# Unit 1's values in two signalled halves over four banks, an earlier copy of round 0's fifth product, and two unused products instead of three

## The edit

In `values(1)` the results of pair 0 stay in banks 6 and 7, those of pair 1 go to banks 2 and 3, and a new semaphore `half_out` is signalled behind pair 0. `sum_up(1)` waits for `half_out` first and for `local_out` only ahead of pair 1. TensorE waits for `atp_copied` to be 2 ahead of `values(1)` (the wait stood already ahead of `pooled_values(1)`). The unused products become two instead of three and write bank 4 instead of bank 3. On ScalarE `copy_m5(0)` moves from behind the first two `t_highs` of the last tile to directly behind `copy_tile`.

```diff
--- before.py
+++ after.py
@@ -79,7 +79,7 @@
 
 BANKS = {0: (0, 1, 4, 0, 0), 1: (2, 3, 4, 2, 6)}
 V_BANKS = (6, 7)
-POOLED_OUT1 = 5
+POOLED_OUT1, OUT1 = 5, 2
 LATER_BANKS = (6, 7, 6, 6, 6)
 
 UNIT_AT = ((2, -1), (3, 6), (4, F_BLOCKS), (5, F_BLOCKS + 7))
@@ -201,6 +201,7 @@
         turned, pooled_turned = semaphore("turned"), semaphore("pooled_turned")
         at_copied, atp_copied, up_copied = semaphore("at_copied"), semaphore("atp_copied"), semaphore("up_copied")
         local_out, pooled_out = semaphore("local_out"), semaphore("pooled_out")
+        half_out = semaphore("half_out")
         x_summed, x_hi, x_lo = semaphore("x_summed"), semaphore("x_hi"), semaphore("x_lo")
 
         w_hi_done, w_lo_pool, w_lo_dve = semaphore("w_hi_done"), semaphore("w_lo_pool"), semaphore("w_lo_dve")
@@ -381,6 +382,12 @@
         def out_view(unit):
             first = banks_of(unit)[4]
             return banks[:, first:first + 2, 0:8 * WIN].rearrange("p r (g q) -> p r g q", q=WIN)
+
+        def out_of(unit, b):
+
+            if (unit, b) == (1, 1):
+                return banks[:, OUT1:OUT1 + 2, 0:HP * WIN].rearrange("p r (g q) -> p r g q", q=WIN)
+            return out_view(unit)[:, :, b * HP:(b + 1) * HP, :]
 
         def pooled_out_view(unit):
 
@@ -648,9 +655,11 @@
                 for b, h, par, r in product(range(WINS // 2), range(HP), range(2), range(2)):
                     keys = slice(SLOT_KEYS * r, SLOT_KEYS * r + KEYS)
                     row = 32 * h + QS * par
-                    mm = e.matmul(out_view(unit)[64 * par:64 * par + 64, r, b * HP + h, :],
+                    mm = e.matmul(out_of(unit, b)[64 * par:64 * par + 64, r, h, :],
                                   v[keys, b, P * h + 64 * par:P * h + 64 * par + 64],
                                   at_buf[keys, b, :, row:row + QS], start=True, stop=True)
+                    if unit == 1 and (b, h, par, r) == (0, HP - 1, 1, 1):
+                        mm.then_inc(half_out, 1)
                 mm.then_inc(local_out, 1)
 
             def wait_split(block):
@@ -818,10 +827,12 @@
             e.wait_ge(at_copied, 2)
             pooled_values(1)
             e.wait_ge(ld_v1, 32)
+
+            e.wait_ge(atp_copied, 2)
             values(1)
 
-            for i in range(3):
-                e.matmul(banks[:, 3, :], ident, work0["a_loc"][:, 0:512], start=True, stop=True)
+            for i in range(2):
+                e.matmul(banks[:, 4, :], ident, work0["a_loc"][:, 0:512], start=True, stop=True)
 
 
             for n in range(MLP_STEPS):
@@ -1089,8 +1100,8 @@
 
             copy_m1(0)
             copy_tile(TILES - 1)
+            copy_m5(0)
             t_highs(TILES - 1, 0, 2)
-            copy_m5(0)
             t_highs(TILES - 1, 2, 2)
             make_c11(0)
             b_highs(TILES - 1)
@@ -1172,7 +1183,11 @@
                 e.tensor_tensor(x[:, b, LO], x_full[:, b, LO], x[:, b, HI].bitcast(F32), ALU.subtract).then_inc(x_lo, 1)
 
             def sum_up(unit):
-                e.wait_ge(local_out, unit + 1)
+                if unit == 1:
+
+                    e.wait_ge(half_out, 1)
+                else:
+                    e.wait_ge(local_out, unit + 1)
                 e.wait_ge(up_copied, unit + 1)
                 if unit == 3:
 
@@ -1182,10 +1197,12 @@
                 each = WIN // FACTOR
                 for pair in range(WINS // 2):
                     b = UNIT // XB * unit + pair
+                    if (unit, pair) == (1, 1):
+                        e.wait_ge(local_out, 2)
                     for r in range(2):
                         up = work_of(unit)["up"][:, :, each * (2 * pair + r):each * (2 * pair + r + 1)]
                         dst = x_full[:, b, LO, :, WIN * r:WIN * (r + 1)].rearrange("p h (s t) -> p h s t", t=FACTOR)
-                        src = out_view(unit)[:, r, pair * HP:(pair + 1) * HP, :].rearrange("p h (s t) -> p h s t", t=FACTOR)
+                        src = out_of(unit, pair)[:, r, :, :].rearrange("p h (s t) -> p h s t", t=FACTOR)
                         e.tensor_tensor(dst, src, bcast_last(up, FACTOR), ALU.add).then_inc(x_summed, 1)
             def split_low(block):
                 c, fb = block
```

## The program it belongs to

```python
# attention (B=2, H=8, S=576, D=64), factor 4
def sm_attn(qq, kk, vv):
    s = scale * np.matmul(qq, kk.transpose(0, 1, 3, 2))
    a = np.exp(s - np.max(s, axis=-1, keepdims=True))
    a = a / (np.sum(a, axis=-1, keepdims=True) + 1e-09)
    return np.matmul(a, vv)
q_d, k_d, v_d = (t.reshape(B, H, S // 4, 4, D).mean(axis=3) for t in (q, k, v))
out_up = np.repeat(sm_attn(q_d, k_d, v_d), 4, axis=2)
# local attention: the same softmax on q, k, v, masked to |i - j| < 4
out = out_up + out_local                      # -> x of 1152 tokens x 512

# MLP: 512 -> 2048 -> 512
r = np.maximum(x @ w_in, 0.0)
x = (s * (r * r) + b) @ w_out

# 4 experts: 512 -> 1024 -> 512, all of them on every token
p = domain_probs / (domain_probs.sum(-1, keepdims=True) + 1e-09)
for e in range(4):
    out += p[:, e:e + 1] * (np.maximum(x @ w1[e], 0.0) @ w2[e])
```

## Baseline

| what | before |
|---|---|
| median of 3 runs | 634.76 us |
| the profiled execution's own time | 633.86 us |
| its span in the profile | 632.1 us |
| TensorE matmul busy | 617.6 us (98%) |
| VectorE, ScalarE, GpSimd busy | 281.4, 236.4, 243.3 us |
| share of TensorE in the chain that ended last | 96% |
| granted TensorE clock, mean | 0.999 |

### One profiled run, no edit

The page is one execution under the profiler, slowest core; times in us unless marked ns, Lnnn a source line. Parts: engine busy times, 40 slices in busy tenths (PEclk is TensorE's granted clock), DMA queues, the critical chain, the costliest instruction groups (busy, mean ns, idle before and its releaser), DMA issues.

```text
span 632.1 us, 11294 instructions
## 1 busy us (share of the span) xinstructions
PE 617.6 (98%) x4754; PEld 573.6 (91%) x4754; DVE 281.4 (45%) x477; ACT 236.4 (37%) x443; POOL 243.3 (38%) x210
## 2 busy tenths in 40 slices
PE   4999999999999999999999999999999999999997
PEld 3699999999999999999888999888999888999886
DVE  7465663534354233656332356332455332455332
ACT  4765563334334324445221244320344420344220
POOL 5575460010004315775720185620286610384000
PEclk9999999999999999999999999999999999999999
DMA  9794310100000014001000410100420000300111
GB/s 299 269 324 152 77 58 1 52 31 2 1 1 1 1 33 167 34 35 34 33 1 0 167 51 18 35 0 5 163 67 1 34 1 20 147 34 2 51 50 50
DMA packets 9206, 39.53 MB, mean 63 GB/s; under 512 B 1196, under 2 KB 1324, under 8 KB 7604
## 3 DMA queue, kind: packets, MB, share of 16 engines
q1 hardware_dynamic: 9012, 38.70, 17.9%
q10 hardware_dynamic: 144, 0.12, 0.1%
HBM read 36.45 MB, written 2.36 MB: 61 GB/s over the span
## 4 chain that ended last, share of the span: by engine, by line
PE 96%; DVE 2%; ACT 1%; DMA 1%; issue 1%; SPq 0%; DVEq 0%; ACTq 0%
PE banks L789 31%; PE banks L712 28%; PE banks L679 15%; PE banks L699 15%; PE banks L588 1%; PE banks L639 1%; PE banks L651 1%; PE banks L601 1%; PE banks L617 1%; DMA q_in<-q_dram 1%; PE banks L824 0%; PE banks L610 0%; PE banks L626 0%; PE banks L671 0%; PE banks L584 0%
## 5 line engine op out<-in xcount | busy, mean ns | idle before, releaser
L712 PE MATMUL banks<-t_form,a_form 128*128 128x288 f32 x768 | 117.7, 295 | 0.0
L789 PE MATMUL banks<-w_hi,eg_hi 128*128 128x512 f32 x288 | 112.1, 389 | 0.0
L789 PE MATMUL banks<-w_hi,eg_lo 128*128 128x512 f32 x288 | 112.1, 389 | 0.0
L789 PE MATMUL banks<-w_lo,eg_hi 128*128 128x512 f32 x288 | 112.0, 389 | 0.0
L712 PEld LDWEIGHTS banks<-t_form,a_form 128*128 128x128 f32 x768 | 107.3, 188 | 0.0
L679 PE MATMUL banks<-x,w_hi 128*128 128x384 f32 x376 | 98.1, 342 | 0.2 <-DVE g_lo L1290 0.2
L712 PE MATMUL banks<-b_form,a_form 128*128 128x288 f32 x576 | 92.1, 295 | 0.7 <-ACT m_sum L1004 0.7
L712 PEld LDWEIGHTS banks<-b_form,a_form 128*128 128x128 f32 x576 | 81.8, 188 | 1.2 <-ACT m_sum L1004 0.9
L1023 ACT ACTIVATE eg_hi<-h 128x1024 fp32r<-128x1024 f32 x36 | 38.2, 1061 | 118.8 <-PE banks L789 118.8
L679 PEld LDWEIGHTS banks<-x,w_hi 128*128 128x128 f32 x376 | 67.3, 188 | 1.6 <-issue 0.9
L1288 DVE SCALAR_TENSOR_TENSOR banks<-g_full,consts,banks 128x384 f32<-128x384 f32 x48 | 29.9, 622 | 79.1 <-ACT g_full L1063 78.9
(11 more groups left out here) (115 smaller groups left out, 840.1 us busy)
## 6 DMA issues: line engine op xcount, KB each, us to landing
a_raw<-w_dram SPq DMA_DIRECT2D x16, 512.0 KB, 3.3
w_lo_full<-w_dram SPq DMA_DIRECT2D x4, 2048.0 KB, 8.2
w_raw<-w_in_dram SPq DMA_DIRECT2D x3, 1024.0 KB
w_raw<-w_out_dram SPq DMA_DIRECT2D x3, 1024.0 KB
v_buf<-vwin_dram SPq DMA_DIRECT2D x12, 216.0 KB
q_in<-q_dram SPq DMA_DIRECT2D x6, 384.0 KB, 5.7
out_dram<-acc SPq DMA_DIRECT2D x6, 256.0 KB, 2.0
v_tok<-vtok_dram SPq DMA_DIRECT2D x1, 1280.0 KB, 10.0
```

Source lines behind the costliest of these rows:

```text
L712: mm = e.matmul(bank_of(u, which), w, m, start=start and k == 0 and j == 0, stop=k == KB // 2 - 1 and j == 2, skip_group_check=True)
L789: mm = e.matmul(bank, a[:, f, :], w[:, f, :], start=(f == 0 and j == 0), stop=(f == E_BLOCKS - 1 and j == 2))
```

## Measured

New time over old: 0.9984, so close to no change.

| what | before | after |
|---|---|---|
| median, 22 runs each | 634.57 us | 633.62 us |
| lowest to highest | 633.47 to 636.49 us | 632.86 to 635.1 us |
| ratio of the times, 95% interval | | 0.9984 (0.9976 to 0.9992) |
| span of the profiled execution | 632.1 us | 631.9 us |
| its own time | 633.86 us | 633.65 us |

The kernel became 0.95 us faster, 0.15%, and the interval of the ratio excludes 1. The single profiled executions differ by only 0.2 us, so one place gained and another shows a loss. A view's "issue" is idle time in which the engine waited for nothing that the profile shows; the chain of waits is the chain of work that ended last, followed back step by step to what released it.

What follows compares the result with a forecast made beforehand. TensorE, 98% busy where the change acts, was taken as the limit, so shortening an early gap should reach the end. The terms 0.25 + 0.85 = 1.1 us led from 634.76 to 633.7 us, likely range 632.8 to 634.7.

Steps and rivals of the forecast that it cites:

- two terms: 0.25 us between unit 1's values and the first MLP product, and 0.85 us in round 0 of the first expert.
- the copy of round 0's fifth product: First expert, round 0: moved ahead, the copy fits into ScalarE's idle time and TensorE's gap vanishes, 0.85 us.
- round 1 had slack: First expert: the highs behind the moved copy start as before, and round 1 has slack enough; no loss counted.
- The half signal: Unit 1's values: signalling the first half early brings nothing, since VectorE's sum also needs ScalarE's copy of the pooled part.
- the unused product: Ahead of the first MLP product: one of three unused products fewer, at most about 0.7 us, counted as 0.25 us.
- The way to a slower end: Instruction stall moves into real products and grows, three of 0.79 us: about 636.3 us; slower by over 0.2%, chance 0.05.

## Looking back

### Why the prediction was right

Predicted were 633.7 us (632.8 to 634.7) and most likely a difference within 0.2%; measured were 633.62 us and 0.15%. The sum hit, 1.1 us against 0.95, but its two terms did not split as foreseen: one was 0.25 us too large, the other 0.12 us too small. That these partly cancel is luck.

**The main cause: the copy of round 0's fifth product.** The prediction said that ScalarE had finished x's last tile at 255.82 and idled 0.85 us until VectorE's first form, while the copy stood behind two highs of these forms and TensorE's weight loads waited 0.94 us for it; moved ahead the copy would fit into the idle time and give 0.85 us. That is what happened. After the change the copy starts right behind the tile's copies (256.53 us) and the groups of six loads follow each other every 0.79 us with no hole. With this move alone the kernel took 633.54 us, 0.84 us less than the kernel before beside it; with everything but this move it took 634.51 us, 0.13 us more. In the profiles the stretch from the first seven-product matmul to the last expert matmul is 376.03 us in all four kernels that have the early copy and 377.00 us in the two without, so the term is 0.97 us, a little larger than the 0.85 foreseen: it is the loads' wait of 0.94 us and not ScalarE's idle time of 0.85.

**Nothing was held up in round 1.** The prediction said that the highs behind the copy would start as before and that round 1 had slack. The highs of x's forms behind the copy now start after 0.50 us of idle time, still released by VectorE, and the 0.97 us won stand at the end of the stretch, which leaves no room for a later loss.

**The half signal brought nothing, as foreseen.** VectorE's sum over unit 1 waits for two things, and ScalarE's copy of the pooled part comes last: before the change the copy ended at 24.81 and the sum started at 24.92, after it 25.29 and 25.39. An earlier signal for the other input cannot show.

**The step that was mis-sized is the unused product.** The prediction counted 0.25 us for taking one of three away, as a value between "the stop of 0.79 us goes with it" and "the stop is tied to the instruction stream and only moves on". The second is what the profiles bear out. With unit 1's halves and two unused products, and the copy put back, the time is 634.51 us against 634.38: no gain is seen, though the interval of the ratio (0.9995 to 1.0014) is too wide to exclude 0.25 us. In the profiles TensorE stops three times, ahead of the first MLP product and behind it, and from the end of the first stop to the end of the third it needs 10.56 us in both kernels with three unused products, and 10.59, 10.86 and 10.88 us in the three with two. In the profile of the whole change the stop moved from the last unused matmul to behind the first real weight load, and ends 6.21 us after the end of the one ahead of it (6.10 before). With the copy put back it ended after 5.67 us, and the next stop took the 0.43 us back: it grew from 0.17 to 0.73 us.

That TensorE waits at these stops for its next 256 instructions is inferred from three things. Between the ends of the first two stops lie exactly 256 instructions in each of five executions, with three unused products or two. A 16 KB packet on the instruction queue started 2.2 to 2.6 us ahead of the end of 14 of the 15 stops. And in the one exception, with 2 MB of weight loads put later, the packet started 2.4 us earlier than with the whole change, and the stop shrank from 0.98 to 0.43 us; but it was 0.43 us as well with the copy put back and the loads untouched. No run changes the instructions' arrival alone. Fewer columns of unused work only make TensorE arrive at that wait earlier.

With those loads put later the packet started 1.3 us behind the end of the stop before instead of 3.7, and the first MLP product started at 27.58 instead of 28.15; the following stop then took the 0.57 us back. That the other DMA traffic sets a packet's time is not shown by it: the next packet, with the DMA engines almost idle, came 2.6 us behind the stop, later than the 2.2 us of the kernel before under 131 GB/s. That kernel was nevertheless the fastest, at 632.93 us, and why was not settled.

The Trainium skill, in "Runtime: NRT & Kernel Launch", section "Instruction fetch mechanics", says that an engine's instructions are fetched in blocks of 16 KiB, 256 instructions, by the sequencer's own DMA queue. This trace agrees, with 37 packets and 0.61 MB for 9508 matmul and load records, and with 256 instructions from stop to stop. The same section calls the cost of crossing a block "mostly hidden"; in this stretch of short matmuls it is not, if the stops are such crossings: they took 0.53, 0.79 and 0.17 us before, and the last two 0.98 and 0.59 us after. Where the two differ, the measurement decides.

**The way to a slower end did not come about, but another is near.** The prediction's fear was that the stops grow with one unused product less, to 636.3 us. With two unused products the granted clock stayed at 1.00 through this stretch of the profiled execution. With none, TensorE idled 2.45 us, the clock fell to 0.50 for some 3 us, the next matmuls took 1.55 us longer, and the kernel took 634.64 us. The slower end came from the clock and not from growing stops.

### What to carry to other kernels

When an engine runs its program in order, look for a short instruction on which the limiting engine waits and which stands behind others that themselves wait for a third engine. Here the idle time of ScalarE ahead of them (0.85 us) was wide enough for the copy (0.41 us), and the whole hole of 0.94 us closed.

Ahead of an earlier signal, look which of the awaited things comes last; if it is the other one, the signal is worth nothing. And where a wait is called "issue" in a stretch of many short matmuls, count the instructions from one such wait to the next and compare its end with the packets of the instruction queue before shortening the work around it.

### What the runs showed of the hardware

Packets of 16 KB on the instruction queue go with TensorE's stops in a stretch where 254 matmuls and loads between two stops took 5.3 us (21.46 to 26.77): in five kernels 14 of 15 stops ended 2.2 to 2.6 us after a packet's start. After the first stop the packet started 3.2 to 3.7 us later in five kernels under 411 to 420 GB/s of DMA traffic, and 1.3 us later in the one with 2 MB of loads put later, under 246 GB/s. After the second stop it started 2.1 to 2.2 us later under 131 to 148 GB/s, 2.4 and 2.7 us later under 117 to 119 GB/s, and 2.6 us later at 3 GB/s: the busier DMA engines did not make it later there.

Without the unused products an idle time of TensorE of 2.45 us was followed by about 3 us at half the granted clock; with two unused products ahead of it an idle time of 1.33 us left the clock at 1.00. The Trainium skill, in "TensorE: Matmul & The Clock Gate", part "The HAM clock gate", tells of these two levels, 1.2 and 2.4 GHz; the windows view agrees with 0.50 and 1.00.

The start of the program scatters between executions: the first seven-product matmul began at 251.08 to 252.30 us in six profiled executions, and in the five with three stops the differences stand already at the end of the third, at about 32 us. One of the causes is seen before 20 us: 24 weight loads of unit 1's pooled scores, at 14 us, took 0.65 us before and 1.15 in the profiled execution after the change, although nothing in the change touches them. What makes them slow in one execution and not in another stays open.
